# A pooled-attention kernel whose query tiles are taken two by two

**Trace summary.** One profiled execution on the slowest core, in us unless ns is written; L12 is line 12 of the kernel. 1 busy time (PEld: TensorE's weight loads), 2 busy tenths in 40 slices (PEclk: granted clock), 3 DMA queues, 4 the chain that ended last, 5 costly groups with the idle time before them and its releaser, 6 DMA issues.

```text
span 869.3 us, 15646 instructions
## 1 busy us (share of the span) xinstructions
PE 844.2 (97%) x5912; PEld 668.6 (77%) x5912; DVE 439.6 (51%) x499; ACT 340.9 (39%) x655; POOL 293.6 (34%) x206
## 2 busy tenths in 40 slices
PE   5899999999999999999999999999999999999998
PEld 3576666676666766666558999999999999999997
DVE  6777787778888777888454213212212212212111
ACT  4565666665665666666333321211211211111110
POOL 3667756657756557762027520000000000000000
PEclk9999999999999999999999999999999999999999
DMA  5788899988899998886693000001000000001001
GB/s 205 207 233 226 228 243 244 246 232 223 235 230 249 242 237 230 223 229 151 166 333 102 1 1 37 1 0 37 1 1 36 0 0 36 0 0 37 1 1 37
DMA packets 47746, 111.66 MB, mean 128 GB/s; under 512 B 10336, under 2 KB 14560, under 8 KB 47712
## 3 DMA queue, kind: packets, MB, share of 16 engines
q1 hardware_dynamic: 34080, 71.67, 31.4%
q10 hardware_dynamic: 13632, 39.52, 15.9%
HBM read 49.81 MB, written 4.72 MB: 63 GB/s over the span
## 4 chain that ended last, share of the span: by engine, by line
PE 86%; SPq 3%; DVE 3%; issue 2%; ACT 2%; DMA 2%; ACTq 1%; DVEq 0%
PE trio L780 23%; PE trio L791 23%; PE trio L397 16%; PE solo L436 14%; PE solo L415 6%; SPq L278 3%; PE solo L441 2%; DMA pT<-stage 1%; DVE neg_max L650 1%; ACT probs L525 1%; PE solo L768 1%; ACTq L631 1%; PE trio L116 1%; ACT pT L535 1%; DMA q_rawA<-in_q_dram 1%
## 5 line engine op out<-in xcount | busy, mean ns | idle before, releaser
L650 DVE TENSOR_REDUCE neg_max<-trio 128x1 f32<-128x1152 f32 x144 | 194.7, 1352 | 74.3 <-PE trio L397 74.0
L525 ACT ACTIVATE probs<-trio,neg_max 128x1152 f32<-128x1152 f32 x144 | 176.2, 1224 | 111.8 <-DVE neg_max L650 111.8
L891 DVE SCALAR_TENSOR_TENSOR hT<-trio,hT 128x384 fp32r<-128x384 f32 x96 | 53.6, 558 | 272.6 <-ACT hT L850 272.4
L791 PE MATMUL trio<-w_hi,hT 128*128 128x512 f32 x576 | 179.4, 392 | 0.0
L850 ACT ACTIVATE hT<-trio 128x384 fp32r<-128x384 f32 x96 | 47.3, 493 | 304.3 <-PE trio L780 304.3
L436 PE MATMUL solo<-pT,v_keysA 128*64 128x256 f32 x576 | 159.5, 389 | 3.5 <-DMA pT<-stage 2.3
L436 PE MATMUL solo<-pT,v_keysB 128*64 128x256 f32 x576 | 159.5, 389 | 0.0
L660 DVE STREAM_TRANSPOSE stage<-probs 128x768 f32<-128x768 f32 x144 | 139.4, 968 | 10.5 <-DMA pT<-stage 10.4
L780 PE MATMUL trio<-uT_hi,w_hi 128*128 128x384 f32 x384 | 131.2, 342 | 0.0
L780 PE MATMUL trio<-uT_lo,w_hi 128*128 128x384 f32 x384 | 129.5, 337 | 0.0
L780 PE MATMUL trio<-uT_hi,w_lo 128*128 128x384 f32 x384 | 128.8, 336 | 0.0
(11 more groups left out here) (90 smaller groups left out, 1293.9 us busy)
## 6 DMA issues: line engine op xcount, KB each, us to landing
pT<-stage SPq DMA_DIRECT2D x248, 120.0 KB, 2.3
pT<-stage SPq DMA_DIRECT2D x256, 96.0 KB, 4.2
w_raw<-in_moe_w_ch_dram SPq DMA_DIRECT2D x16, 512.0 KB, 10.6
q_rawA<-in_q_dram ACTq DMA_DIRECT2D x14, 576.0 KB, 6.0
q_rawB<-in_q_dram ACTq DMA_DIRECT2D x14, 576.0 KB, 7.4
k_rawA<-in_k_dram ACTq DMA_DIRECT2D x16, 384.0 KB, 5.0
k_rawB<-in_k_dram ACTq DMA_DIRECT2D x16, 384.0 KB, 4.4
v_keysA<-in_v_dram ACTq DMA_DIRECT2D x16, 288.0 KB, 3.6
```

The source lines that it names most:

```text
L525: nc.scalar.activation(probs[(p + t) % 2][:, :].rearrange("p (c n) -> p c n", c=3), score_banks(p, t), ACT.Exp, bias=neg_max[:, t:t + 1], ...
L650: nc.vector.tensor_reduce(neg_max[:, t:t + 1], score_banks(p, t), XY, ALU.max, negate=True).then_inc(max_ready, 1)
L791: mm = pe.matmul(ps_acc[:, n, :], hT[:, a, f % 2, n * P:(n + 1) * P], w2[b][:, f, :], start=(f == 0 and e == 0), stop=(f == NF - 1 and e = ...
L891: nc.vector.scalar_tensor_tensor(out=hT[:, 1, f % 2, :], in0=ps_h[:, f % 2, 0:C3], scalar=0.0, in1=hT[:, 0, f % 2, :].bitcast(F32), op0=AL ...
```

**Old kernel.**

| what | before |
|---|---|
| median of 3 runs (lowest to highest) | 868.14 us (867.47 to 868.47) |
| profiled execution | 871.09 us, its span 869.3 us |
| TensorE busy, whole span | 844.2 us (97%) |
| VectorE / ScalarE busy, whole span | 439.6 us / 340.9 us |
| 240 to 360 us: TensorE / VectorE / ScalarE busy | 118.88 / 96.80 / 76.09 us |
| 240 to 360 us: share of the DMA engines, granted clock | 0.91, 1.00 |
| one pair of heads, from V's first piece at 195.49 us to that at 221.52 us | 26.03 us |
| in it: scores of the ninth tile (17 matmuls), at 213.88 us | 1.96 us |
| in it: V's piece of three key tiles, behind matmuls of V's own shape, at 195.49 us | 1.30 us |

**Task.**

```python
# 4 batches, 8 heads, 1152 positions, head size 64, float32
q_pool = q.reshape(B, H, S // 2, 2, D).mean(axis=3)            # 576 queries
scores = scale * np.matmul(q_pool, k.transpose(0, 1, 3, 2))    # 576 x 1152
scores = scores - np.max(scores, axis=-1, keepdims=True)
attn = np.exp(scores)
attn = attn / (np.sum(attn, axis=-1, keepdims=True) + 1e-09)
x = heads_side_by_side(np.matmul(attn, v))                     # 4 x 576 x 512
h = xt @ U @ V                                                 # mixing over positions, rank 32
u = x + h.transpose(0, 2, 1)
out = u + np.maximum(u @ w_ch1, 0.0) @ w_ch2                   # 512 -> 2048 -> 512
```

**Patch.** The loops of the three engines go over two tiles at a time, u and u+1, and their body holds two pairs of heads (18 tiles). TensorE's order becomes: scores of u+1, scores of u+2, transposes of u, two of V's pieces, transposes of u+1. VectorE's becomes: blocks of u, (at u = 0 and 8) normalising, maximum of u+1, maximum of u+2, blocks of u+1. ScalarE's becomes: exponential of u+1, copy of u, exponential of u+2, copy of u+1; the last copy of V's product out of PSUM stands ahead of the exponential of u+2, at u = 6 and u = 16. The inversion of the sums and the transposes of the output come at other steps. In the last two tiles (u = 16) the transposes of u stand between the two scores. A few small steps of the end of attention and of the network's first chunk change places.

```diff
-            VALUES_AT = {0: (0, 6, 9), 1: (0, 0, 2), 2: (0, 2, 4), 3: (0, 4, 6),
-                         4: (1, 6, 9), 5: (1, 0, 2), 6: (1, 2, 4), 7: (1, 4, 6)}
-            COPY_AT = {3: 0, 7: 1}
-            TURN_AT = 8
+            PIECES = ((0, 6, 9), (0, 0, 2), (0, 2, 4), (0, 4, 6), (1, 6, 9), (1, 0, 2), (1, 2, 4), (1, 4, 6))
+            TWO = 2 * NQT
+            VALUES_AT = {0: (0, 1), 2: (2, 3), 4: (4, 5), 6: (6, 7), 8: (0,), 10: (1, 2, 3), 12: (4,), 14: (5, 6), 16: (7,)}
+            TURN_AT = (0, 8)
+            COPY_FIRST_AT, COPY_LAST_AT = (4, 12), (6, 16)
...
+            def tile(m, u):
+                return 2 * m + u // NQT, u // NQT % 2, u % NQT
+            def each_two(eng, body):
+                body(0, True, False)
+                with eng.Fori(1, PAIRS // 2 - 1) as m:
+                    body(m, False, False)
+                body(PAIRS // 2 - 1, False, True)
...
-                    if t == 0 and not first:
-                        if not (isinstance(i, int) and i == 1):
-                            pe.wait_ge(x_ready, i - 1)
...
-                def turn_halves(i, last=False):
-                    if not last:
-                        pe.wait_ge(pT_done, tiles(i + 2, 0))
+                def turn_halves(i, turned=0):
+                    if not (isinstance(turned, int) and turned == 0):
+                        pe.wait_ge(pT_done, turned)
...
-                def pair(m, p, first, last):
-                    i = 2 * m + p
-                    for t in range(NQT):
-                        ahead = (i, p, t + 1) if t < MID else (i + 1, 1 - p, 0)
-                        if not (last and t == MID):
-                            scores(*ahead, begin=first and t < MID)
-                        if t == 0 and not first and not (isinstance(i, int) and i == 1):
-                            turn_halves(i - 2)
-                        if t in VALUES_AT and not first:
-                            values(m - 1 + p, 1 - p, *VALUES_AT[t])
-                        if t == TURN_AT and not first:
-                            turn_out(i - 1)
-                        if last and t == MID:
+                def two(m, first, last):
+                    for u in range(0, TWO, 2):
+                        scores(*tile(m, u + 1), begin=first and u == 0)
+                        if u in TURN_AT and not first:
+                            turn_out(2 * m - 2 + u // MID)
+                            turn_halves(2 * m - 2 + u // MID, tiles(2 * m, u))
+                        if u + 2 == TWO:
+                            turn_probs(*tile(m, u), False)
+                        if not (last and u + 2 == TWO):
+                            scores(*tile(m, u + 2))
+                        if u in TURN_AT and not first:
+                            pe.wait_ge(x_ready, 2 * m - 1 + u // MID)
+                        if u + 2 < TWO:
+                            turn_probs(*tile(m, u), first and u < NQT)
+                        for n in VALUES_AT[u]:
+                            if u >= MID:
+                                values(m, 0, *PIECES[n])
+                            elif not first:
+                                values(m - 1, 1, *PIECES[n])
+                        if last and u + 2 == TWO:
                             pe.wait_ge(u_in, 16)
                             mix_low(pe, 0, 0)
-                        turn_probs(i, p, t, first)
-                each_pair(pe, pair)
+                        turn_probs(*tile(m, u + 1), first and u + 1 < NQT)
+                each_two(pe, two)
+                turn_out(PAIRS - 2)
...
-                def pair(m, p, first, last):
-                    i = 2 * m + p
+                def step_loads(m, u, first):
+                    i, p, t = tile(m, u)
                     more = not (isinstance(i, int) and i >= PAIRS - 2)
-                    for t in range(NQT):
-                        if t in COPY_AT and not first:
-                            copy_out(i - 1, COPY_AT[t])
-                        if t == 0 and not first and not (isinstance(i, int) and i == 1):
-                            normalise_halves(i - 2)
-                        if t < MID:
-                            softmax(i, p, t + 1, first)
-                        copy_probs(i, t, first)
-                        if t == MID and not last:
-                            softmax(i + 1, 1 - p, 0, False)
-                        if t == 0 and not first:
-                            guard_sums(i - 1, 1 - p)
-                        what = (FIRST_LOADS_AT if first else LOADS_AT).get(t, "")
-                        if what and (more or what[0] == "v"):
-                            loads(what, i, p)
+                    what = (FIRST_LOADS_AT if first and u < NQT else LOADS_AT).get(t, "")
+                    if what and (more or what[0] == "v"):
+                        loads(what, i, p)
+                def two(m, first, last):
+                    for u in range(0, TWO, 2):
+                        if u in COPY_FIRST_AT and not (first and u < MID):
+                            copy_out(2 * m - 1 + (u >= MID), 0)
+                        if u in TURN_AT and not first:
+                            normalise_halves(2 * m - 2 + u // MID)
+                        if u + 2 == TWO:
+                            copy_probs(2 * m + 1, u % NQT, False)
+                        softmax(*tile(m, u + 1), first and u + 1 < NQT)
+                        if u + 2 < TWO:
+                            copy_probs(2 * m + u // NQT, u % NQT, first and u < NQT)
+                        step_loads(m, u, first)
+                        if u in COPY_LAST_AT and not (first and u < MID):
+                            copy_out(2 * m - 1 + (u >= MID), 1)
+                        if not (last and u + 2 == TWO):
+                            softmax(*tile(m, u + 2), first and u + 2 < NQT)
+                        copy_probs(2 * m + (u + 1) // NQT, (u + 1) % NQT, first and u + 1 < NQT)
+                        if u in TURN_AT and not (first and u == 0):
+                            guard_sums(2 * m - 1 + u // MID, 1 - u // MID)
+                        step_loads(m, u + 1, first)
                 softmax(0, 0, 0, True)
-                each_pair(act, pair)
+                each_two(act, two)
...
-                def pair(m, p, first, last):
-                    i = 2 * m + p
-                    for t in range(NQT):
-                        if t < MID:
-                            row_max(i, p, t + 1)
-                        elif not last:
-                            row_max(i + 1, 1 - p, 0)
-                        if t == TURN_AT and not first:
-                            normalise(i - 1)
-                        turn_blocks(m, p, t, first)
-                        if t == 1 and not first:
-                            invert(i - 1, 1 - p)
-                each_pair(dve, pair)
+                def blocks(m, u, first):
+                    if u + 1 == TWO:
+                        dve.wait_ge(out_full, 4 * m + 2)
+                    turn_blocks(m, *tile(m, u)[1:], first and u < NQT)
+                def two(m, first, last):
+                    for u in range(0, TWO, 2):
+                        blocks(m, u, first)
+                        if u in TURN_AT and not first:
+                            normalise(2 * m - 2 + u // MID)
+                        row_max(*tile(m, u + 1))
+                        if not (last and u + 2 == TWO):
+                            row_max(*tile(m, u + 2))
+                        if u == 2 and not first:
+                            invert(2 * m - 1, 1)
+                        if u == MID + 4:
+                            invert(2 * m, 0)
+                        blocks(m, u + 1, first)
+                each_two(dve, two)
+                normalise(PAIRS - 2)
...
-                    if first and f < MIX:
-                        mix_back(pe, 1, f)
+                    if first and 1 <= f < MIX:
+                        mix_back(pe, 1, f if f > 1 else 0)
...
```

More of the change, by code:

```diff
@@ L483, in pair @@
                             pe.wait_ge(u_in, 16)
                             mix_low(pe, 0, 0)
-                        turn_probs(i, p, t, first)
-                each_pair(pe, pair)
+                        turn_probs(*tile(m, u + 1), first and u + 1 < NQT)
+                each_two(pe, two)
+                turn_out(PAIRS - 2)
                 last = (PAIRS // 2 - 1, 1)
                 mix_low(pe, 0, 1)
-                turn_halves(PAIRS - 2)
-                for step in range(4):
-                    values(*last, *VALUES_AT[step])
+                turn_halves(PAIRS - 2, NQT * PAIRS)
@@ L494, in attend_tensor @@
+                for n in range(4):
+                    values(*last, *PIECES[n])
                 for r in range(2, ROUNDS):
                     mix_low(pe, 0, r)
-                values(*last, *VALUES_AT[4])
                 pe.wait_ge(x_whole, PAIRS - 1)
@@ L500, in attend_tensor @@
                     mix_low(pe, 1, r, 0, DM - D)
```

(17 more changed lines are left out.)

**Estimate beforehand.** The prediction took a 5.28 us VectorE and ScalarE loop to outlast TensorE's 4.75 in most doubles: nine sum to about 53 us against 52.1, 1 us more eight times, some 7 us slower; 874 us, 860 to 887 in 8 of 10.

**Outcome.** New time over old: 1.0041, so close to no change.

| what | before | after |
|---|---|---|
| median (lowest to highest) of 14 runs each | 868.53 us (867.37 to 873.52) | 873.18 us (870.63 to 875.04) |
| ratio to before, 95% interval | | 1.0041 (1.0026 to 1.0056) |
| span of the profiled execution | 869.3 us | 871.6 us |
| mean of six spans of two pairs of heads, about 90 to 405 us | 51.84 us | 52.50 us |
| shortest of these spans | 51.45 us | 51.77 us |

The kernel is 0.4% slower, with an interval that lies above 1. A span of two pairs is read from the start of one normalising of VectorE to the start of the next but one. The two profiled executions lie closer together than the medians: the one before took 871.09 us, 2.6 above its median, so the traces differ by 2.3 us and the medians by 4.65. Where the rest lies, no trace shows.

A forecast was written before the change was run, and what follows sets the result against it.

The forecast's parts named there:

- TensorE's fewer starts, about 0.35 us for two tiles: TensorE in attention: two tiles have four matmul starts in place of six, taking 5.12 to some 4.75 us.
- A closed round over VectorE and ScalarE of 5.28 us for two tiles (a double): Attention: maximum, exponential, copy, second exponential and blocks, then the next maximum, form a loop of 5.28 us for two tiles.
- That it outlasts TensorE's 4.75: Attention: the 5.28 us loop is longer than TensorE's 4.75 us for two tiles and the 5.12 of before.
- The double at the end of a pair's product with V, where a copy stands ahead of the exponential, near 8 us: Attention at u = 6: scores, transposes, V and copies precede the exponential of u+2, blocks and normalising; near 8 us.
- Doubles with five or six key tiles of V stay on TensorE (5.2 to 6.1): Attention's doubles with five or six key tiles of V: TensorE, not the loop, sets their 5.2 to 6.1 us.
- 53 us for nine doubles: Attention, two pairs of heads after the change: the nine doubles sum to about 53 us, against 52.1 before.
- 52.1 us for two pairs before: Attention before the change: two pairs of heads, or nine doubles, take 52.1 us.
- 1 us eight times: Attention: nine doubles take 1 us more than before, eight times over, so some 7 us slower.
- The ends of attention "change by little": End of attention and the network: their time changes by little.

**Why the prediction was right, and which of its steps were wrong.**

The forecast was 874 us, slower; measured were 873.18 us and a ratio of 1.0041 (1.0026 to 1.0056). The direction and the size were right, the reason only in half: the new order did take back what TensorE won, but no more than that. That the kernel came out slower and not level is due to waits for DMA, which the prediction left out of its sum. That part was luck.

**The main cause.** Taking tiles two by two frees TensorE: its busy time in two pairs of heads fell from 51.28 to 49.79 us. Two things stand against that.

The first is the new order of VectorE and ScalarE around normalising. A maximum now comes behind the blocks of the tile before it (whose exponential, once in two pairs of heads, stands behind a copy of the product with V) and behind normalising, then come its exponential and a copy, and only then TensorE's next transposes. With half of the loads left out, so that DMA waits were nearly gone, TensorE was idle 1.95 us in two pairs and not 0.45; 1.12 of it was one such wait for ScalarE's copy and 0.38 another. Two pairs took 51.75 to 51.81 us in the middle of attention, and the kernel before takes 51.74 to 51.78 there. Shortening VectorE's blocks at every other tile by 0.4 us on top brought these two waits to 0.82 and 0.04 us and the kernel from 866.66 to 862.22 us; both cuts in the kernel before left it where it was (ratio 0.9995).

The second made the kernel slower than before: VectorE's waits for blocks moved by DMA grew from 4.3 to 10.7 us (85 to 405 us). With half of the loads left out they fell to 1.4 us and the kernel to 866.66 us, 6.5 us less than the changed kernel. Each of six spans of two pairs was longer than with half of the loads by this wait less 0.8 to 0.9 us.

**TensorE's fewer starts, about 0.35 us for two tiles: right.** Two tiles' scores in a row took 1.94 us, where two apart took 1.07 each, and V in one run has one start of 0.15 us where it had two.

**A closed round over VectorE and ScalarE of 5.28 us for two tiles (a double): right. That it outlasts TensorE's 4.75: mostly wrong.** The round measured 5.21 to 5.28 us, with two of its pieces off by 0.1 us against each other (the second exponential starts 0.37 us after the copy and not 0.48, the blocks 1.35 us after that exponential and not 1.23). But 4.75 us holds for scores, transposes and four key tiles of V without the ninth tile's share. TensorE's 49.79 us are 5.53 for the average of nine doubles, more than the round; of three in a row TensorE took 5.64, 4.86 and 5.23 us, and only the lighter two lie below 5.28.

**The double at the end of a pair's product with V, where a copy stands ahead of the exponential, near 8 us: mis-sized.** It took 7.20 us. The copy did hold up the exponential (0.95 us idle and 0.4 of copies). Putting it behind the exponential brought the kernel to 870.49 us, 2.7 less, but the stall came back as a wait of normalising for the output's transposes, and two pairs without a wait for moved blocks took 51.81 us, no less than with half of the loads. The gain goes with shorter waits for moved blocks, at most 1.5 us each and not 2.3; that these are its cause was not tested.

**"Doubles with five or six key tiles of V stay on TensorE (5.2 to 6.1)", and so 53 us for nine doubles: wrong.** Two of the three such doubles, with six key tiles and with five and the output's transposes, took 5.28 and 5.21 us; the third took 6.21. I took the longer of TensorE's and the round's time for each double by itself. But TensorE makes the next scores while the round is still running in a light double, and spends that lead in a heavy one, so over a stretch it is the sums that compete: four doubles took 21.61 us in the changed kernel and 21.63 with the round shortened, with the length only moved between them. Nine doubles without DMA waits sum to 51.74 us, not 53.

**52.1 us for two pairs before: wrong by 0.3.** I doubled the longer of two pairs that alternate, 26.0 and 25.7 us; two together take 51.77.

**Waits for moved blocks: left out of the sum.** The mean of two pairs grew by 0.66 us (51.84 to 52.50), and with half of the loads it is 51.73. Instead of 1 us eight times from the order alone, the order gave nothing and the waits for DMA gave the difference.

**The ends of attention "change by little": roughly right.** By the starts of the same normalisings, the changed kernel was 1.3 us late at 90 us, 5.3 late at 401 us, 3.2 late at 450 us and 2.3 late at the end. So some 3 us of the loss in the middle came back at the end of attention and in the network's first chunk, 2.1 of them by 450 us. The kernel before waits 3.54 us for moved blocks at 417 us and the changed one doesn't; whether that or a small reordering gave them was not tried.

Why the waits for moved blocks grew was only argued, from their blocks being staged at other moments beside the same loads. The moves of 96 KB did not get slower by the change (4.4 us to landing before, 4.1 after), those of 120 KB did (2.3 to 3.4 us). SyncE issues the moves one by one at about 0.59 us each, and in the chain ahead of one wait the issues take the time from 221.75 to 231.5 us and the last landing 2.23, so that the moment at which the issues start counts too. Shown is that fewer bytes of loads take the waits away.

**What to carry to other kernels.**

When a reordering frees the engine that sets the pace, write down the new order of the other engines as a closed round (each step to the next until the first comes again) and hold its sum against the freed engine's work for the same tiles, with every piece of them counted: here 5.28 us against 5.53 on the average, and not against the 4.75 of a light double. Then look for the steps that something more is put into (here normalising and a copy), as the freed engine waits there. Compare sums over a whole stretch, not the larger of the two tile by tile, because the engine with buffers ahead carries its lead from light steps to heavy ones. And an engine off the critical path (VectorE was busy 80% of the time here) hides its waits for DMA, which show as soon as it is in the round itself; the probe that separates the two is to leave out bytes of the traffic that shares the DMA engines.

**What the runs showed that was not expected.**

- Putting one 1.36 us maximum ahead of the blocks and of normalising cost 13 us (886.45 against 873.18): V's next piece waits for normalising to read the shared PSUM bank, 16.4 us of TensorE's time between 85 and 405 us and not 2.2; the granted clock there was 0.97 and not 1.00. How much of the cost each has was not separated.
- In the first pair of heads the column of the granted clock and the pace of the matmuls don't agree. Before the change the column reads 1.00 from 10 to 30 us, yet the score matmuls of 384 columns start 0.32 us apart (the 1.2 GHz level) until 30 us. In the changed kernel they start 0.17 to 0.19 us apart around 14.5 us, 0.32 apart from 19.2 to 21.8 us, after TensorE had waited 2.42 us for ScalarE, and 0.17 apart at 25 us; the column reads 0.64 from 15 to 20 us and 0.68 from 20 to 25. So the lower reading is no sign that the change lost time to the clock there.
- Halving the loads (K, Q and V of each pair) let untouched moves of 96 KB land in 2.5 us and not 4.1.
